# Attention of tiles 2 and 3 placed further forward, with its loads and small copies moved

**Profiler page.** How to read it: one execution, slowest core, us unless ns; L and a number is a source line. 1 busy time by engine, 2 the same in 40 slices (tenths; PEclk the granted TensorE clock), 3 DMA queues, 4 the chain that set the end, 5 groups by cost and what they waited for, 6 DMA issues and landing times.

```text
span 487.9 us, 8981 instructions
## 1 busy us (share of the span) xinstructions
PE 468.7 (96%) x3053; PEld 451.2 (92%) x3053; DVE 327.2 (67%) x640; ACT 215.1 (44%) x546; POOL 238.0 (49%) x255
## 2 busy tenths in 40 slices
PE   7998899989999999998999999998999999999996
PEld 5887899979999999998999999998999999988996
DVE  7585984958887554669888564578889532237563
ACT  2352455353645424155745424245655422245652
POOL 6431556726657225335657324245666422235673
PEclk9999999997999999999999999999999999999999
DMA  7867446172444593222454394214443310004563
GB/s 115 176 127 164 132 118 202 40 193 47 116 114 117 107 145 93 68 66 74 110 119 115 102 155 114 68 26 103 120 117 91 96 37 0 1 12 120 135 125 100
DMA packets 83129, 49.82 MB, mean 102 GB/s; under 512 B 43508, under 2 KB 81932, under 8 KB 83084
## 3 DMA queue, kind: packets, MB, share of 16 engines
q1 hardware_dynamic: 82940, 49.08, 42.4%
q10 hardware_dynamic: 144, 0.16, 0.1%
HBM read 47.23 MB, written 2.00 MB: 101 GB/s over the span
## 4 chain that ended last, share of the span: by engine, by line
PE 71%; DVE 14%; issue 6%; POOL 3%; ACT 3%; DMA 2%; SPq 0%; DVEq 0%; ACTq 0%; POOLq 0%
PE bank L1127 36%; PE bank L1140 15%; PE bank L1143 7%; PE bank L1086 4%; DVE u L866 2%; PE bank L1074 2%; DMA shared<-in_moe_w_out 2%; PE bank L1022 2%; DVE xr L820 2%; DVE xn L827 1%; DVE win L836 1%; PE bank L1081 1%; PE bank L1097 1%; POOL w L975 1%; PE bank L1179 1%
## 5 line engine op out<-in xcount | busy, mean ns | idle before, releaser
L983 POOL TENSOR_TENSOR hidT<-hid,hidT 128x384 fp32r<-128x384 f32 x112 | 117.7, 1051 | 196.8 <-ACT hidT L606 196.7
L606 ACT CAST hidT<-hid 128x384 fp32r<-128x384 f32 x112 | 57.4, 513 | 118.7 <-DVE hid L849 77.4
L1127 PE MATMUL bank<-x2T,win 128*128 128x384 f32 x512 | 102.1, 344 | 1.9 <-DVE win L836 1.1
L1127 PEld LDWEIGHTS bank<-x2T,win 128*128 128x128 f32 x512 | 90.0, 193 | 3.4 <-DVE win L836 2.1
L843 DVE SCALAR_TENSOR_TENSOR u<-th,bank 128x384 f32<-128x384 f32 x48 | 26.5, 552 | 75.9 <-ACT th L631 75.9
L1127 PE MATMUL bank<-xT,wg 128*128 128x384 f32 x384 | 75.3, 338 | 2.0 <-DVE u L843 2.0
L1127 PE MATMUL bank<-xT,wv 128*128 128x384 f32 x384 | 75.5, 339 | 0.6 <-DVE hid L849 0.6
L1127 PEld LDWEIGHTS bank<-xT,wg 128*128 128x128 f32 x384 | 65.6, 188 | 3.8 <-DVE u L843 2.3
L1127 PEld LDWEIGHTS bank<-xT,wv 128*128 128x128 f32 x384 | 66.7, 188 | 1.6 <-DVE hid L849 0.9
L1140 PE MATMUL bank<-w,hidT 128*128 128x320 f32 x360 | 63.6, 312 | 1.3 <-POOL w L975 1.2
L975 POOL TENSOR_TENSOR w<-shared,w 128x320 fp32r<-128x320 f32 x60 | 53.3, 888 | 14.2 <-ACT w L625 14.2
(11 more groups left out here) (138 smaller groups left out, 630.0 us busy)
## 6 DMA issues: line engine op xcount, KB each, us to landing
shared<-in_moe_w_out SPq DMA_DIRECT2D x38, 320.0 KB, 5.4
shared<-in_moe_w_in SPq DMA_DIRECT2D x34, 256.0 KB
dx<-m_rows SPq DMA_DIRECT2D x9, 512.0 KB, 4.1
shared<-in_moe_w_in SPq DMA_DIRECT2D x34, 128.0 KB
k_in<-in_k SPq DMA_DIRECT2D x12, 160.0 KB, 4.3
v_in<-in_v SPq DMA_DIRECT2D x12, 160.0 KB, 4.6
o_in<-in_o_gate SPq DMA_DIRECT2D x12, 160.0 KB, 4.4
shared<-in_moe_w_gate SPq DMA_DIRECT2D x6, 256.0 KB
```

The lines of the kernel that those rows point to most:

```text
L606: a.copy(hidT[:, i % NH, 0], hid[:, i % 2]).then_inc(s_hid_hi, 1)
L983: gp.tensor_tensor(hidT[:, i % NH, 1], hid[:, i % 2], hidT[:, i % NH, 0].bitcast(F32), ALU.subtract).then_inc(s_hid_lo, 1)
L1127: last = te.matmul(dst, w[:, blk, col:col + P], x[:, part, xb, :], start=(n == 0), stop=(n == len(terms) - 1))
```

**Starting point.**

| what | us |
|---|---|
| median time | 489.48 |
| the profiled execution, its own time | 489.75 |
| its span | 487.9 |
| TensorE (PE) busy | 468.7 (96%) |
| weight loads of TensorE (PEld) busy | 451.2 (92%) |
| VectorE (DVE) busy | 327.2 (67%) |
| ScalarE (ACT) busy | 215.1 (44%) |
| GpSimd (POOL) busy | 238.0 (49%) |

**Computes.**

```python
# attention, per batch and head, for every time step
C = f_stab * C + i_stab * outer(v, k);  n = f_stab * n + i_stab * k
y = sigmoid(o_gate) * (C @ q) / max(abs(n @ q), 1)
x = y as rows of 1536 tokens x 320
# layer 1, 320 -> 1536 -> 320
xn = x / sqrt(mean(x * x) + 1e-6) * rms_g
x2 = (silu(xn @ w_gate) * (xn @ w_val)) @ w_out
# layer 2, 320 -> 2048 -> 320
h = x2 @ w_in
out = (max(h, 0) + alpha * min(h, 0)) @ w_out2
```

**Patch.** The table `MARKS` is replaced by two explicit lists: one for the attention of tile 1 (beside tile 0), one for that of tiles 2 and 3. In the second, group 2 reaches `state` in layer 1, and its `inter`, `S` and `intra` stand at the passage between the layers, `inter` ahead of `S`. ScalarE's copies of the 64 repeated columns (`xn[:, g, DM:DUP]`) of groups 0 and 1 move behind the `norm` of group 2. The weight pieces of layer 1 from the seventh on are split two steps later, three of them are requested ahead of tile 1's inputs, and the first `w_in` loads of layer 2 no longer wait for the last `w_out` piece; the first `w_out2` load does. Loads of tile t+2's gate rows and first group stand ahead of the store of tile t.

```diff
-MARKS = [(0, 0), (2, 0), (10, 6), (14, 7), (34, 22), (35, 23), (37, 24), (38, 25), (57, 37), (58, 37), (68, 38), (69, 40), (71, 40)]
+BEHIND_FIRST = {
+    ("val", 3): "rows0", ("out1", 2): "rows1", ("gate", 4): "rows2", ("out1", 3): "rows3 rows4 rows5",
+    ("val", 5): "gates0", ("gate", 6): "qT0", ("val", 6): "kT0", ("out1", 5): "D00", ("gate", 7): "D10",
+    ("val", 7): "S0", ("out1", 6): "state0", ("gate", 8): "inter0", ("val", 8): "intra0",
+    ("gate", 9): "qT1", ("val", 9): "kT1", ("out1", 8): "norm0", ("val", 10): "D01", ("out1", 9): "D11",
+    ("gate", 11): "S1", ("out1", 10): "state1", ("x2", 0): "inter1", ("x2T", 0): "intra1",
+    ("in", 2): "qT2 kT2", ("out2", 0): "scale0", ("out2", 1): "norm1", ("out2", 2): "D02", ("in", 5): "D12",
+    ("in", 6): "S2", ("in", 7): "state2", ("in", 8): "inter2", ("out2", 6): "intra2", ("out2", 7): "scale1",
+    ("out2", 8): "norm2", ("out2", 9): "scale2", ("out2", 13): "xT0", ("out2", 14): "xT1 xT2"}
+BEHIND = {
+    ("val", 1): "rows0", ("out1", 0): "rows1", ("gate", 2): "rows2", ("val", 2): "rows3", ("out1", 1): "rows4 rows5",
+    ("gate", 4): "gates0", ("gate", 5): "qT0", ("val", 5): "kT0", ("out1", 4): "D00", ("gate", 6): "D10",
+    ("val", 6): "S0", ("out1", 5): "state0", ("gate", 7): "inter0", ("val", 7): "intra0",
+    ("out1", 6): "qT1 kT1", ("gate", 8): "norm0", ("val", 8): "D01", ("out1", 7): "D11",
+    ("gate", 9): "S1", ("val", 9): "state1", ("out1", 8): "inter1", ("gate", 10): "intra1", ("val", 10): "qT2",
+    ("out1", 9): "kT2 scale0", ("gate", 11): "norm1", ("val", 11): "D02 D12",
+    ("out1", 10): "state2", ("x2", 0): "inter2", ("x2T", 0): "S2", ("in", 1): "intra2",
+    ("out2", 1): "scale1", ("out2", 3): "norm2", ("out2", 5): "scale2", ("out2", 13): "xT0", ("out2", 14): "xT1 xT2"}
...
-LATE_BEHIND = [1] + list(range(2, 2 * (len(PIECES) - EARLY) + 1, 2))
+LATE_BEHIND = [1] + list(range(4, 2 * (len(PIECES) - EARLY) + 3, 2))
...
             load_rows(1)
+            for n in range(EARLY, EARLY + 3):
+                load_piece(n)
             for g in range(G):
                 load_group(1, g)
             load_qk(1, 0)
-            for n in range(EARLY, len(PIECES)):
+            for n in range(EARLY + 3, len(PIECES)):
...
-            sp.wait_ge(s_w_hi, len(PIECES))
+            sp.wait_ge(s_w_hi, len(PIECES) - 1)
             sp.wait_ge(s_wgv_lo, 2 * NPC)
             sp.wait_ge(s_wv_lo, NPC)
-            sp.wait_ge(s_wo_lo, NPC)
             for p in range(2):
                 load_win(p, p)
+            load_qk(1, 2)
+            sp.wait_ge(s_wo_lo, NPC)
             load_w2(0, 0, 0)
-            load_qk(1, 2)
             spread_m(1, 2)
-            stream(0)
-            store(0)
-            for t in range(1, NT - 1):
-                load_rows(t + 1)
-                for g in range(G):
-                    load_group(t + 1, g)
-                load_qk(t + 1, 0)
+            for t in range(NT - 1):
                 stream(t)
+                if t < NT - 2:
+                    load_rows(t + 2)
+                    load_group(t + 2, 0)
+                    load_qk(t + 2, 0)
                 store(t)
+                if t < NT - 2:
+                    for g in range(1, G):
+                        load_group(t + 2, g)
             stream(NT - 1)
...
# ScalarE
+                elif what == "norm" and g == G - 1 and not opening(t):
+                    for c in range(G - 1):
+                        act.wait_ge(s_xn, BACK + G * t + c + 1)
+                        a.copy(xn[:, c, DM:DUP], xn[:, c, DM - REM:DM]).then_inc(s_xn_dup, 1)
-                elif what == "scale":
+                elif what == "scale" and (opening(t) or g == G - 1):
```

More of the change, by code:

```diff
@@ L63 @@
     ATT += [("qT", _g), ("kT", _g)] + [("norm", _g - 1)] * (_g > 0) + [("D0", _g), ("D1", _g), ("S", _g)]
-    ATT += [("scale", _g - 1)] * (_g > 0) + [("state", _g), ("inter", _g), ("intra", _g)] + [("norm", _g)] * (_g == G - 1)
+    ATT += [("state", _g), ("inter", _g), ("intra", _g)] + [("scale", _g - 1)] * (_g > 0) + [("norm", _g)] * (_g == G - 1)
 ATT += [("scale", G - 1)] + [("xT", g) for g in range(G)]
+OPEN = [a for a in ATT if a[0] not in ("scale", "xT")]
+for _g in range(1, G):
+    OPEN.insert(OPEN.index(("S", _g)) + 1, ("scale", _g - 1))
+OPEN.append(("scale", G - 1))
 MLP = [("gate", 0), ("val", 0)]
@@ L72, with steps, merged @@
 MLP += [("out2", J2 - 2), ("out2", J2 - 1), ("y", 0)]
-MARKS = [(0, 0), (2, 0), (10, 6), (14, 7), (34, 22), (35, 23), (37, 24), (38, 25), (57, 37), (58, 37), (68, 38), (69, 40), (71, 40)]
-def merged():
-    out, k = [], 0
-    for n, item in enumerate(MLP):
-        out.append(("mlp", item))
[L84 to L89, removed]
+def steps(text):
+    return [(word[:-1], int(word[-1])) for word in text.split()]
+BEHIND_FIRST = {
[8 rows of a table added]
+BEHIND = {
[8 rows of a table added]
+def merged(behind):
+    out = []
+    for item in MLP:
+        out.append(("mlp", item))
+        out += [("att", a) for a in steps(behind.get(item, ""))]
+    assert sorted(a for kind, a in out if kind == "att") == sorted(ATT)
     return out
@@ L102 @@
 PIECE_BEHIND = [("inter", 0), ("scale", 0), ("inter", 1), ("scale", 1), ("inter", 2)]
-OPENING = [a for a in ATT if a[0] != "xT"] + [("xT", G - 1)]
+OPENING = OPEN + [("xT", G - 1)]
 for _g in range(G - 1):
@@ L113 @@
 KEEP_GATE = 5
-LATE_BEHIND = [1] + list(range(2, 2 * (len(PIECES) - EARLY) + 1, 2))
-MERGED = merged()
+LATE_BEHIND = [1] + list(range(4, 2 * (len(PIECES) - EARLY) + 3, 2))
+MERGED = merged(BEHIND)
 EPILOGUE = [("mlp", m) for m in MLP]
@@ L122 @@
 FIRST = []
-for _item in MERGED:
+for _item in merged(BEHIND_FIRST):
     FIRST.append(_item)
@@ L768, in blocks, with keys @@
                                      src.rearrange("p (c b f) -> p c b f", c=PAIRS, b=4)[:, :, :, 0:QS])
+            def keys(n):
+                dve.wait_ge(s_load_kd, 64 * (n - G + 1))
+                dve.wait_ge(s_S_mm, BACK + 2 * n)
+                blocks(kT, kd).then_inc(s_kT, 1)
             def att(what, g, t):
@@ L779, in att @@
                     blocks(qT, qd(n)).then_inc(s_qT, 1)
[L780 to L783, removed]
+                elif what == "kT" and not opening(t) and (t > 1 or g < G - 1):
+                    keys(n)
                 elif what == "S":
@@ L817, in att @@
                     dve.wait_ge(s_xr, BACK + n + 1)
+                    dve.wait_ge(s_xn, BACK + n)
                     vec.scalar_tensor_tensor(xa[:, :, :], xr[:, :, :], 0.5, wide(den[:, 2, :], P, H, D), ALU.mult, ALU.mult).then_inc(s_xa, 1)
@@ L850, in mlp @@
                     if j == J1 - 1:
+                        if t == 0:
+                            keys(2 * G - 1)
                         split_win(t, 0)
@@ L957, in att @@
                     decay(n + 1, g + 1, int(what == "S"))
-                elif what == "qT" and g < G - 1 and not opening(t):
+                elif what == "qT" and not opening(t) and (t > 1 or g < G - 1):
                     drop(n)
-                elif what == "inter" and g == G - 2 and not opening(t):
+                elif what == "inter" and g == G - 2 and t == 1:
                     drop(n + 1)
-                elif what == "kT" and (g < G - 1 or opening(t)):
+                elif what == "kT" and (t != 1 or g < G - 1):
                     weigh(n, g, t)
-                elif what == "intra" and g == G - 2 and not opening(t):
+                elif what == "intra" and g == G - 2 and t == 1:
                     weigh(n + 1, g + 1, t)
@@ L1022, in keep, with last_scores_late @@
                     te.matmul(quad(GV[1]), identR[:, :], mid(maskR[:, :], P, 4, CH), start=True, stop=True)
+            def last_scores_late(t, g):
+                return t > 1 and g == G - 1
             def att(what, g, t):
@@ L1068, in att @@
                         pe.wait_ge(s_hsum, n)
+                        if last_scores_late(t, g):
+                            pe.wait_ge(s_tmp, n + 1)
                     else:
@@ L1077, in att @@
                 elif what == "inter":
-                    pe.wait_ge(s_pT, BACK + 2 * n + 1)
+                    if last_scores_late(t, g):
+                        pe.wait_ge(s_qT, n + 1)
+                        pe.wait_ge(s_hsum, n)
+                    else:
+                        pe.wait_ge(s_pT, BACK + 2 * n + 1)
                     pe.wait_ge(s_C, BACK + n)
@@ L1105, in att @@
                     elif g == 0:
+                        pe.wait_ge(s_pT, BACK + 2 * (G * t + G))
                         pe.wait_ge(s_tmp, G * t + G)
```

**Predicted.** TensorE was taken to bound the kernel almost everywhere (busy 468.7 of 487.9 us), with gains only in idle time, slow clock and small waits. The terms 3.5 + 1.0 + 0.6 = 5.1 us gave 484.4 us, range 480.5 to 489.5 us.

**Outcome.** Slower: a run takes 1.5% more time than it did.

The changed kernel takes 497.54 us (median of four, 495.87 to 499.56) against 489.75 us (median of four, 489.46 to 490.58) for the kernel before. The ratio is 1.015, with a 95% interval of 1.0111 to 1.0188. It is slower by 7.8 us, where 5.1 us faster was forecast.

The account below looks back on a forecast made before the run.

Parts of the forecast that it names:

- Step one of the prediction: Tile 0's passage to layer 2: most of TensorE's wait and of the clock loss behind it go, 3.5 us.
- Step two: Layer 1 of tile 0: attention placed clear of the weight splits may save 1 us more of its stalls.
- Step three: Tiles 2 and 3: moved group relieves VectorE early in layer 2, layer 1 gets denser; 0.3 us gained for each.
- The stated other side: Later splits delay layer-2 output weights, half clock stays, denser layer 1 adds about 1 us in three tiles: 492.5 us.

Follow-up runs that it names:

- the two repairs: Changed kernel with group 2's exponentials put behind the last gate step and group 1's norm behind the last hidden block: 492.92 us, 1.0026 times the kernel before.

**Why the prediction was wrong.**

**The main cause.** The new list moves the attention of the last group of 128 tokens of tiles 2 and 3 forward, into the end of layer 1 of the tile before. There TensorE waits for the passage to layer 2, at which ScalarE and VectorE copy the result of layer 1 and TensorE transposes it. VectorE's normalisation of the middle group (2.0 us of multiplying and squaring) now stands in front of the last hidden block, and ScalarE's eight exponentials (2.45 us) in front of the copies that TensorE transposes. In tiles 1 and 2 TensorE then waits 0.64 us for the hidden block and 1.96 us for the copies, where it had waited 0.85 us once; a third new wait, 0.66 us, is for GpSimd, which masks the same group's exponents ahead of a product that TensorE needs. With the normalisation alone moved behind the last hidden block the kernel took 491.05 us, 1.0012 times the kernel before (0.9978 to 1.0046), against 1.0149 (1.012 to 1.0177) unmoved, each measured beside the kernel before on its own chip. With the exponentials alone moved ahead of the last hidden block it took 492.58 us, ratio 1.0039. With the attention of tiles 2 and 3 put back as it was it took 490.93 us, ratio 1.0014. No run moved GpSimd's work alone.

**How 2 us of waits a tile become 7.8 us.** From one tile's first gate matmul to the next, tile 1 took 111.90 us before and 113.7 to 114.0 us after, so the waits cost about 2 us net in each of two tiles. In tile 2 the clock falls to half, 1.2 of 2.4 GHz, right behind the waits: 16 matmuls took 5.32 us instead of 3.04. In tile 1 the same waits left it at 1.00. Nine matmuls without any use in the waits kept the clock at 1.00, and the time fell from 498.57 to 496.04 us on one chip, though the transposes came no earlier. So about 2.5 of the 7.8 us are shown to be clock behind these waits, and about 4 us, read from the tile periods, are the waits themselves. "TensorE: Matmul & The Clock Gate" of the Trainium skill, in "Part 1: The HAM clock gate", says that "the default state is throttled, and activity releases the throttle". The trace agrees: the clock fell after a stretch with TensorE busy for 4.76 of 8 us, and did not when the gap was filled. It also shows that such a stretch need not bring the fall: TensorE was busy for 5.40 of 8 us in tile 1, and the clock stayed.

**Step one of the prediction: tile 0's passage gains 3.5 us.** It held that TensorE's 2.09 us wait and the half clock behind it would go, because the first load of layer-2 output weights would no longer queue behind the input weights. That load did come nearly in time: ScalarE waited 0.73 us for it instead of 2.68. The timeline of ScalarE shows it, first in the kernel before, then in the kernel after the change (start, length, instruction, idle time before it):

```profile
106.43 0.46 ACT L625 CAST w<-shared 128x320 fp32r<-128x320 f32 x1 [2.68 <-DMA shared<-in_moe_w_out]
```

```profile
107.24 0.46 ACT L656 CAST w<-shared 128x320 fp32r<-128x320 f32 x1 [0.73 <-DMA shared<-in_moe_w_out]
```

But another load took its place. The key block of the last group of the second attention tile is now transposed by VectorE ahead of its splits and its copy at this passage. The timeline of VectorE in the kernel after the change:

```profile
106.69 1.11 DVE L798 STREAM_TRANSPOSE kT<-kd 128x512 f32<-128x512 f32 x1 [2.09 <-DMA kd<-in_k]
107.66 1.67 DVE L872 TENSOR_TENSOR win<-shared,win 128x384 fp32r<-128x384 f32 x2
109.25 0.48 DVE L894 COPY shared<-bank 128x320 f32<-128x320 f32 x1
```

VectorE waits 2.09 us for the keys, its copy ends at 109.87 us instead of 105.36, and TensorE waits 0.34 and 1.18 us. The first 24 matmuls of layer 2 take 6.37 us against 6.80 before. The prediction followed the one load that had been late and did not ask what the change put in front of VectorE's part of the same handover. From the last hidden block to the first matmul of layer 2 it took 9.51 us, against 9.74 before. Of the 3.5 us nearly nothing came.

**Step two: the weight splits stand clear, 1 us in layer 1 of tile 0.** The stalls of 1.49 and 0.58 us for VectorE between 56 and 63 us went, as forecast. One of 1.99 us came for the gate rows, whose items were moved later and closer together, with the gate matmuls right behind them. In the profiled execution it is followed by a slower clock (0.75 and 0.82 in two stretches of four microseconds), but with the attention of tiles 2 and 3 put back the same 1.99 us wait had a clock of 1.00 behind it. With that attention put back, the whole kernel measured between 0.12% faster and 0.39% slower than the kernel before. Whether the stalls saved the forecast 1 us is not shown. From the first gate matmul of tile 0 to that of tile 1, and without what the clock lost there, the one trace of the kernel before has about 116.8 us, that of the changed kernel 115.5 us, and that with the attention of tiles 2 and 3 put back 118.2 us.

**Step three: the moved group gains 0.3 us beside each of tiles 1 and 2, after a denser layer 1.** Here the sign was wrong, and this step made the miss: each tile lost about 2 us to waits, and tile 2 its clock as well. The relief of layer 2 was real. From the first `in` matmul of tile 1 to the next gate, 50.54 us became 46.59, of which the `state`, `inter` and `S` moved away account for 2.57 us (0.67, 0.81 and 1.09 from start to start), so 1.4 us were gained. But from the first gate matmul to the first `in`, 61.36 us became 67.37, 3.4 us more than the moved work. The prediction gave the denser layer 1 no price of its own and did not look at which items stand last in VectorE's and ScalarE's queues ahead of the passage. "PSUM — Partial Sum Buffer" of the Trainium skill, in "Engine vs sequencer instructions", calls ScalarE's, VectorE's and GpSimd's queues strict FIFO. The trace agrees: the inputs of the exponentials were ready at 224.13 us, when ScalarE was idle, but it waited for the hidden block until 226.15 and came to them at 228.41.

**The stated other side, 492.5 us.** It named a denser layer 1, about 1 us in each of three tiles, and a half clock that stays at tile 0. The denser layer 1 was right in kind and too small, about 2 us in each of two tiles, and the half-clock stretch behind tile 2's wait was not counted. The half clock at tile 0 stayed, but not for the stated reason, that ScalarE still waits for the output weights: that wait fell to 0.73 us.

**What stays open.** About 1.3 us of the 7.8 us are left when the waits and tile 2's clock are taken off; tile 0 may hold them, since up to its end the profiled execution lost about 6.9 us to the clock against 3.4 us before, but no run shows it. In all eight traces the pause in the opening just after 40 us is alike, 1.99 to 2.01 us. Yet in the six with the new list for tiles 2 and 3 the clock is below 1.00 behind it, and in the other two, the kernel before and the one with that list put back, it is 1.00. The kernel with the list put back has the same instructions in that stretch, and what decides the clock there was not shown. The same holds for the half clock at tile 0's passage: in the trace with the normalisation alone moved, whose tile 0 is unchanged, TensorE waited 0.24 and 1.13 us there, and the first 16 matmuls of layer 2 took 3.03 us at a clock of 1.00. It was also not tried to move the key block of tile 0 behind the passage.

**What to carry to other kernels.**

Work moved to an engine with free time costs nothing only where nothing behind it in that engine's queue is awaited. Look at the last items before each handover between stages, and keep them empty on every engine that takes part, not only on the one that was late before. Where two engines each hold a part of the same handover, taking work from one shows the other: the two repairs here were no better together (1.0026) than one of them alone (1.0012). And price a wait of TensorE at its length plus the clock that may fall behind it.

**What the runs showed of the hardware.**

- A clock loss can follow waits of which none is longer than 2 us. In tile 2 three stood within 7 us: TensorE busy 2.71 and 2.05 of two times 4 us, then a clock of 0.56 and 0.58. The same pattern one tile earlier, 2.73 and 2.67 of two times 4 us, left the clock at 1.00, and so did the waits of 0.85 us at both passages in the trace of the kernel before.
- The kernel before, unchanged, ran between 487.55 and 494.67 us in 31 executions, and its span follows the mean clock: 486.0 us on average in the four at 0.999, 490.1 us in the five at 0.989. A change of 0.5% in such a kernel cannot be read from a few executions unless the clock of each is read with it.
- Matmuls that nobody reads, put into two waits, took the kernel from 498.57 to 496.04 us.
- VectorE's multiplication of the normalisation has a median of 0.48 us over its twelve executions in the changed kernel, but took 1.12 us at tile 1's passage, while GpSimd worked for 0.97 us on `kw`. That the one lengthened the other was not tested.
